# An RWKV-style attention and two MoE-sized FFNs on one core: the opening's coefficient levels and DMA issues in another order

### What does this kernel compute?

```python
def _attn_ref(r, k, v, w, u):                 # B, H, S, D = 4, 8, 768, 48
    state = np.zeros((B, H, D, D))
    for t in range(S):
        kt, vt, rt, wt = k[:, :, t], v[:, :, t], r[:, :, t], w[:, :, t]
        cur = np.einsum('bhd,bhe->bhde', u[None] * kt, vt)
        y[:, :, t] = np.einsum('bhd,bhde->bhe', rt, state + cur)
        state = wt[..., None] * state + np.einsum('bhd,bhe->bhde', kt, vt)
    return y

x = attn_out.transpose(0, 2, 1, 3).reshape(B * S, H * D)    # 3072 x 384
h = x @ w_in;  g = where(h > 0, h, exp(min(h, 0)) - 1);  x = g @ w_out    # first FFN, 384 -> 2048 -> 384
h = x @ w_in2; g = h * sigmoid(h);                       out = g @ w_out2 # second FFN
```

### What does the change do?

Levels of groups 1 and 2 are issued one behind the other, with the keys' product of group 0 ahead of them; ScalarE copies both before it takes the states and `y` of groups 0 and 1. On SyncE's queue the loads of `nat` for half 2 and of batch 3 stand behind the stores of batch 0's `y`, and the load of batch 4 and the load of weight piece 13 stand behind the load of x and the load of the diagonal coefficients of half 1. GpSimd makes the low parts of pieces 10, 11 and 12 each a place later: piece 10 now behind the first product and the first rescale of half 2.

```diff
@@ SyncE
             store_coef(0)
             load_first_diag(0)
+            store_x(0, 0)
+            store_x(0, 1)
+            ready(SUMS, "prod_ready")
+            sp.dma_start(nat[:], nat_d[2]).then_inc(S["nat_loaded"], 16)
             ready(2 * DOUBLE + 2, "dt_chain")
             load_dt(3, 3)
-            ready(SUMS, "prod_ready")
-            sp.dma_start(nat[:], nat_d[2]).then_inc(S["nat_loaded"], 16)
-            store_x(0, 0)
-            store_x(0, 1)
             ready(2, "y_done")
             load_v(2, 0)
-            ready(4 * DOUBLE + 2, "dt_chain")
-            load_dt(4, 0)
             store_x(1, 0)
             store_x(1, 1)
             store_coef(1)
-            load_weight(13)
             sp.wait_ge(S["w_lo_ready"], 4 * RAW)
             load_first_x(slice(0, HALF), AHEAD // 2, "x_early")
             load_first_diag(1)
+            ready(4 * DOUBLE + 2, "dt_chain")
+            load_dt(4, 0)
+            load_weight(13)
             load_v(3, 1)
             load_weight(14)
@@ ScalarE
             low_weight(EARLY - 1)
-            for gr in range(AHEAD):
-                high_weight(0, EARLY + gr)
-                if gr < AHEAD - 1:
-                    slot(0, (gr + 1) // 2, 2 * ((gr + 1) % 2))
-                first_state(gr)
-                slot(0, gr // 2, 2 * (gr % 2) + 1)
-            high_weight(0, EARLY + AHEAD)
+            high_weight(0, EARLY)
+            slot(0, 0, 2)
+            slot(0, 1, 0)
+            high_weight(0, EARLY + 1)
+            for j in range(2):
+                first_state(j)
+                slot(0, 0, 2 * j + 1)
+            slot(0, 1, 2)
+            for j in range(2):
+                first_state(2 + j)
+                slot(0, 1, 2 * j + 1)
+            for k in range(2, AHEAD + 1):
+                high_weight(0, EARLY + k)
             slot(0, 2, 0)
             high_first_x(slice(0, HALF), 2, "x_early")
             high_weight(0, EARLY + AHEAD + 1)
@@ TensorE
+            keys_values(0, 0, 0, 0, kv_early[0], 2)
             slot(0, 0, 2)
-            for gr in range(AHEAD):
-                b, j = gr // 2, gr % 2
-                keys_values(b // 2, gr, b % 2, j, kv_early[j], 2)
-                values(b // 2, gr, b, j)
-                if gr < AHEAD - 2:
-                    slot(0, (gr + 2) // 2, 2 * ((gr + 2) % 2))
+            slot(0, 1, 0)
+            keys_values(0, 1, 0, 1, kv_early[1], 2)
+            values(0, 0, 0, 0)
+            values(0, 1, 0, 1)
+            slot(0, 1, 2)
+            for j in range(2):
+                pe.wait_ge(S["yt_ready"], j + 1)
+                keys_values(0, 2 + j, 1, j, kv_early[j], 2)
+                values(0, 2 + j, 1, j)
             slot(0, 2, 0)
             up(0, 0, 0, True)
@@ GpSimd
-POOL_WEIGHTS = {(1, 0): (8,), (1, 1): (9,), (1, 2): (10,), (2, 0): (11,), (2, 1): (12,), (2, 3): (13,),
+POOL_WEIGHTS = {(1, 0): (8,), (1, 1): (9,), (2, 0): (10,), (2, 1): (11,), (2, 2): (12,), (2, 3): (13,),
                 (3, 0): (14,), (3, 1): (15,)}
```

### Where does the old version spend its time?

The page is one execution under the profiler, slowest core; times in us unless marked ns, Lnnn a source line. Parts: engine busy times, 40 slices in busy tenths (PEclk is TensorE's granted clock), DMA queues, the critical chain, the costliest instruction groups (busy, mean ns, idle before and its releaser), DMA issues.

```text
span 994.6 us, 25154 instructions
## 1 busy us (share of the span) xinstructions
PE 949.1 (95%) x9584; PEld 780.7 (78%) x9584; DVE 562.2 (57%) x1086; ACT 511.1 (51%) x1458; POOL 239.1 (24%) x175
## 2 busy tenths in 40 slices
PE   5668889999999999999999999999999999999998
PEld 3458888787778777778778888888888888888887
DVE  6948887877786687778634334343343433433433
ACT  4756765765766576566655455443232332322422
POOL 7972555152324414240000022420000000000000
PEclk9669999999999999999999999999999999999999
DMA  9653323443342334332103112301010010000000
GB/s 317 183 146 101 108 69 102 126 120 95 84 127 50 98 107 136 96 84 80 21 12 105 39 48 96 127 1 64 1 63 0 0 63 0 32 32 0 33 1 32
DMA packets 66239, 74.60 MB, mean 75 GB/s; under 512 B 31456, under 2 KB 46176, under 8 KB 64736
## 3 DMA queue, kind: packets, MB, share of 16 engines
q1 hardware_dynamic: 54128, 63.72, 21.2%
q10 hardware_dynamic: 12016, 9.53, 3.4%
HBM read 58.29 MB, written 14.94 MB: 74 GB/s over the span
## 4 chain that ended last, share of the span: by engine, by line
PE 85%; DVE 6%; DMA 2%; issue 2%; ACT 2%; POOL 1%; SPq 1%; ACTq 0%; POOLq 0%; DVEq 0%
PE acc_ps L1022 13%; PE h_ps L1003 13%; PE acc_ps L1024 12%; PE acc_ps L1023 12%; PE h_ps L1004 12%; PE h_ps L1005 12%; PE a_ps L922 2%; DVE rk L554 2%; PE a_ps L971 2%; PE a_ps L976 2%; PE a_ps L935 1%; PE a_ps L949 1%; PE a_ps L932 1%; DVE coef L501 1%; DMA nat<-nat_dram 1%
## 5 line engine op out<-in xcount | busy, mean ns | idle before, releaser
L1003 PE MATMUL h_ps<-x_hi,win_hi 128*128 128x512 f32 (+1 forms) x624 | 236.5, 379 | 16.9 <-DVE g_lo L618 9.8
L618 DVE TENSOR_TENSOR g_lo<-h_ps,g_hi 128x512 fp32r<-128x512 f32 (+1 forms) x208 | 134.8, 648 | 190.2 <-ACT g_hi L796 190.0
L1022 PE MATMUL acc_ps<-g_hi,wout_hi 128*128 128x512 f32 (+1 forms) x624 | 240.3, 385 | 0.0
L796 ACT CAST g_hi<-h_ps 128x512 fp32r<-128x512 f32 (+1 forms) x208 | 115.2, 554 | 232.9 <-PE acc_ps L1024 198.4
L1004 PE MATMUL h_ps<-x_lo,win_hi 128*128 128x512 f32 (+1 forms) x624 | 234.0, 375 | 0.0
L1005 PE MATMUL h_ps<-x_hi,win_lo 128*128 128x512 f32 (+1 forms) x624 | 233.8, 375 | 0.0
L1024 PE MATMUL acc_ps<-g_hi,wout_lo 128*128 128x512 f32 (+1 forms) x624 | 233.1, 374 | 0.0
L1023 PE MATMUL acc_ps<-g_lo,wout_hi 128*128 128x512 f32 (+1 forms) x624 | 233.1, 374 | 0.0
L1003 PEld LDWEIGHTS h_ps<-x_hi,win_hi 128*128 128x128 f32 x624 | 118.7, 190 | 43.4 <-issue 15.4
L1022 PEld LDWEIGHTS acc_ps<-g_hi,wout_hi 128*128 128x128 f32 x624 | 117.9, 189 | 24.3 <-issue 4.4
L1005 PEld LDWEIGHTS h_ps<-x_hi,win_lo 128*128 128x128 f32 x624 | 118.9, 191 | 20.6
(11 more groups left out here) (94 smaller groups left out, 934.8 us busy)
## 6 DMA issues: line engine op xcount, KB each, us to landing
nat<-nat_dram SPq DMA_DIRECT2D x11, 1152.0 KB, 7.4
rk<-dt_dram SPq DMA_DIRECT2D x24, 448.0 KB, 5.4
stage<-wt_dram SPq DMA_DIRECT2D x19, 384.0 KB, 3.1
wb<-dt_dram SPq DMA_DIRECT2D x24, 224.0 KB, 3.6
v_sb<-v_dram SPq DMA_DIRECT2D x24, 192.0 KB, 3.5
a_sb<-coef_dram SPq DMA_DIRECT2D x288, 2.0 KB
z_dram<-ys SPq DMA_DIRECT2D x6, 768.0 KB, 4.9
xn<-z_dram SPq DMA_DIRECT2D x6, 768.0 KB, 5.2
```

What stands on the lines that cost most here:

```text
L618: nc.vector.tensor_tensor(g_lo[:, f % 2, cols], h_ps[f % 2][:, cols], g_hi[:, f % 2, cols].bitcast(F32), ALU.subtract).then_inc(S["g_lo_re ...
L796: nc.scalar.copy(g_hi[:, f % 2, cols], h_ps[f % 2][:, cols]).then_inc(S["g_hi_ready"], 1)
L1003: nc.tensor.matmul(h, win_hi[:, p, c, of], x_hi[:, c, cols], start=(c == 0), stop=False)
L1022: nc.tensor.matmul(acc, wout_hi[:, f // 2, f % 2, of], hi, start=(f == 0), stop=False)
```

### How long did it take before?

| | before |
|---|---|
| median of 3 runs | 995.22 us |
| profiled execution | 996.42 us |
| its span | 994.6 us |
| TensorE matmul busy | 949.1 us (95%) |
| VectorE / ScalarE busy | 562.2 us (57%) / 511.1 us (51%) |
| GpSimd busy | 239.1 us (24%) |
| TensorE busy in 55 to 65 us | 3.49 of 10 us, granted clock 0.50 |
| TensorE busy in 65 to 75 us | 9.58 of 10 us, granted clock 0.84 |
| TensorE busy in 150 to 990 us | 836.15 of 840 us, granted clock 1.00 |

### What was predicted before the run?

With TensorE busy nearly throughout behind 150 us, only the first tile's FFN start, a chain on ScalarE, could move: 995.2 + 3.4 us of later start = 998.6 us. Predicted 998.5 us, range 996.0 to 1001.0 us.

### Did it help?

New time over old: 1.0065, so slower.

The kernel became slower: 1002.71 us (median of 7 runs, 1001.06 to 1004.53) against 996.07 us of the kernel before in the same runs, a ratio of 1.0065 with a 95% interval of 1.0051 to 1.0078. The two profiled executions have spans of 1000.4 and 994.6 us. All of the difference is there by the first store of the first FFN's output: 200.14 us against 194.30, 5.84 us later, and the last stores are issued at 996.54 against 990.71 us, 5.83 us later.

A forecast was written before the change was run, and what follows sets the result against it.

The forecast's parts named there:

- Direction and place: First tile's FFN start: ScalarE's high part of late piece 13 delays the first exponential; slower by over 0.2%, chance 0.72.
- Size: Whole kernel: first exponential near 68 us instead of 64.66, about 3.4 us later, added to 995.2 us.
- Only then may piece 13 be loaded: Opening: piece 13's load waits until GpSimd finishes piece 10's low part, near 63.7 us, nat having landed near 54.
- The load itself: Piece 13's load takes 3.1 us, landing near 66.8 us or, behind the load of batch 4, near 67.5.
- What eats up the gain of the earlier y: VectorE's sum of half 2 waits for GpSimd's product, ahead of x_lo, eating up the gain of x some 1.5 us sooner.
- ready no later than before: First tile's input x is ready no later than before, although the first exponential starts about 3.4 us later.
- at clock 0.50: First tile: TensorE idles at clock 0.50 while the start is late; no time was added for it.
- The strongest way to the other side: Opening: fewer loads share DMA, nat lands by about 50 us, piece 13 is in time, earlier y counts: about 994 us.

### Why was the prediction right in direction and wrong in size?

**Main cause.** ScalarE makes the high part of weight piece 13 ahead of the first exponential of the FFN, and the changed order of the loads made that piece late: ScalarE stood 7.77 us for it, and the first exponential started at 69.07 us instead of 64.66. With that copy moved behind the first two exponentials, and every load left as late as it was, the kernel took 998.61 us beside 996.84 us of the kernel before, a ratio of 1.0005 (0.999 to 1.002; the quotient of these medians is 1.0018), where the change as a whole had 1.0065 (1.0051 to 1.0078).

**Direction and place: right.** The prediction named this wait, said that it would outlast the earlier y, and forecast slower, at 998.5 us with a range up to 1001.0. The time was 1002.71 us, outside the range.

**Size: wrong.** The sum was 3.4 us of late start and nothing behind it, on a base of 995.2 us. In the traces the first part of the FFN came 4.4 us late, and 1.73 us more were lost behind it, with TensorE at half its clock. Against 996.07 us of the kernel before in the same runs the loss was 6.6 us; 0.9 us of the miss is only that this base lay above 995.2.

**"Only then may piece 13 be loaded", at 63.7 us, when GpSimd is done with piece 10: the number was near by luck, the reason was not the one that ended the wait.** The load went out at 63.50 us, but the low part of piece 10 was done at 61.09, 2.6 us ahead of the forecast, since nat was loaded and used sooner (GpSimd began on it at 51.50 us and not near 54). What held the load was its place on SyncE's queue: 16 small loads of diagonal coefficients stand ahead of it, and only to issue them takes 5.82 us, then some 0.8 us for batch 4. With GpSimd's order put back alone the load still went out 7.23 us after the load of x (7.21 in the changed kernel) and the ratio was 1.0062. GpSimd is a gate just behind: with the load alone moved ahead of the 16 loads, SyncE stood waiting for piece 10 instead, everything behind it went out late, ScalarE waited 6.6 us for piece 14, and the ratio was 1.0059. With GpSimd's order put back and the load moved ahead of the 16 loads, both at once, it was 1.0004 (0.9989 to 1.0018).

**The load itself was mis-sized.** The prediction took the median of all such loads, 3.1 us, and allowed some 0.7 us for the load of batch 4 ahead of it. It took 4.69 us, behind 672 KB of batch 4 in a stretch where the DMA engines moved 346 GB/s. So the piece was there at 68.2 us and not at 67.5, which is 0.7 of the 1 us between the forecast 68 us and 69.07; the rest is rounding in the sum, as 67.5 and 0.83 are 68.3.

**What eats up the gain of the earlier y: a wrong step.** The prediction said that VectorE's sum of half 2 would stand ahead of x_lo, the low part of x, and eat the gain there. The sum was done at 59.6 us and VectorE then waited 0.93 us for x_hi. What ate the gain was the last store of y: issued at 49.14 us, 4 us earlier than before, it took 7.06 us to land instead of 2.45, because nat, batch 3 and v (1152, 672 and 192 KB) had just been issued from the same queue, in 44.8 to 46.9 us. So x was loaded at 56.29 us against 55.72, and its high part started at 59.61 us, 0.3 us sooner than before. That x would be "ready no later than before" held, then, but for another reason. With the loads of nat and batch 3 put back ahead of the first stores the store took 1.79 us, x was loaded 9.18 us after the first copy of y instead of 13.67, and half of the loss was gone (ratio 1.0033, 1.0014 to 1.0053), though ScalarE still waited 8.14 us for piece 13. The Trainium skill, "DMA: Bandwidth & Descriptors", section "Queues, rings and completion order", says that on each DMA engine the descriptors of one issuing queue are consumed in ring order; by that rule, the small store starts behind the megabytes issued ahead of it, and the trace agrees, with 7.06 us against 1.79 us for the same store. No run tells such an order from a plain sharing of the DMA engines' rate.

**The step that failed most: TensorE's clock was put at nothing.** The prediction noted that TensorE idles "at clock 0.50" and added nothing for it. TensorE's idle time of 5.1 us came just as the clock rose: it was granted 0.91 to 0.94 in 66 to 70 us, nearly all of it without work, and 0.50 in 70 to 76 us, with work from 71.4 us on. The stretch from the first to the fourth low part of g took 10.86 us instead of 9.13, 1.73 us more. With the 4.42 us by which the first low part was late that makes 6.15 us, of which 5.84 are left at 200 us and at the end. With TensorE kept busy through the wait by 32 spare matmuls the clock stayed at 1.00 and the stretch took 8.57 us, so this term is shown there. It isn't shown in the total, 1007.87 us: the gain of 2.2 us was still there at 183.6 us, and then TensorE stopped for 2.27 us amid its matmuls, the clock was 0.50 behind that, and the gain was gone and more. What makes TensorE stop there is open. The Trainium skill, "TensorE: Matmul & The Clock Gate", Part 1, describes the half-speed clock as the default that recent activity lifts and idleness brings back; the trace agrees, with 0.50 after the idle stretch and 1.00 where it was filled.

**The strongest way to the other side** was that nat would land by about 50 us and piece 13 be in time. GpSimd started on nat at 51.50 us, not far off, but the load of piece 13 hung on SyncE's queue and not on nat.

### What carries over to other kernels?

When a load is moved back in a queue, walk its new place for everything ahead of it: the issue time of many small transfers (16 here cost 5.8 us), each wait in the queue, and the transfers issued ahead of it. Then look at which engine meets the loaded data in program order ahead of work on the critical path, as ScalarE met piece 13 ahead of the exponentials; moving that one copy behind the urgent work gave the loss back, within the interval, without touching a load. Where two gates stand in a row, here 2.4 us apart, undoing one may show nothing, so undo both before the cause is dismissed.

### What did the runs show of the hardware that was not expected?

TensorE stopped in the middle of an unbroken run of small matmuls of group 4's levels, at the same instruction in every order: four short of the last one it stood with nothing that the profile shows to wait for. The wait was 1.86 us before, 4.65 us in the changed kernel with its loads in flight (4.31 to 4.88 us in the five runs that leave these loads where the change put them), and 1.04 us with the two loads put back ahead of the stores. TensorE after:

```profile
49.47 0.47 PE L938 MATMUL a_ps<-e 48*32 48x16 f32 x26
54.58 0.29 PE L938 MATMUL a_ps<-e 48*32 48x16 f32 x4 [4.65 <-issue]
```

With the two loads put back:

```profile
52.40 0.29 PE L938 MATMUL a_ps<-e 48*32 48x16 f32 x4 [1.04 <-issue]
```

Between these two kernels only the order of loads and stores differs, so loading of TensorE's instructions behind the data is a likely cause; the DMA view of 43 to 58 us of the kernel after has one packet of kind "instruction". Six of the eight kernels have a second such stop, of 1.40 to 2.76 us, that ends between 127 and 139 us. The one with 32 more matmuls in the opening has it at 185.5 us instead, and the one with both orders put back has neither. No run isolated the cause, and the stop that ends at 54.58 us was not on the chain. The Trainium skill, "Runtime: NRT & Kernel Launch", section "Instruction fetch mechanics", says that each engine's sequencer fetches its next block of instructions by its own DMA queue and that this is mostly hidden; in this kernel 4.65 us of it, if it is that, were not.
